# Windowed attention feeding two expert layers: q and k turned by VectorE, scores as two 64x64 tiles, and three output products moved

## What was changed

From the second batch on, q and k are loaded as 32-wide pieces (128-byte ones, eight DMAs for a pair of heads where there were four) such that VectorE's transpose of 32x32 blocks turns a whole 128x576 tensor in one instruction (`turn_qk`, eight in a batch). TensorE's transposes of q and k (`pe_use`) and the copies after them stay only in the first batch. In all batches `qT` holds the heads above one another without zeros, and a block's scores are two products of 64 rows and 64 columns of weights, one for each head. Dilated groups now take 128 rows of probabilities instead of 96. In the last batch the output products `pe_out` 0 to 4 stand later: only tile 0 is left before the logits; tile 1 follows them, and tiles 2, 3 and 4 stand in the routing, where two of six fillers fall away.

```diff
 def load_qk(sp, b, i):       # second batch on
-    sp.wait_ge(tr_done, b * TR + 4 * (i - 1))
-    sp.dma_start(t[:, :, h * DH:(h + 1) * DH], src[...].rearrange("o (p j) d -> p (o j) d", j=JT))
+    sp.wait_ge(qk_turned, turned_pairs(b, i - 2))
+    for e in range(2):
+        g = 2 * h + e
+        sp.dma_start(raw[s][n][UNIT * g:UNIT * (g + 1), :].rearrange("x (w e) -> x w e", e=UNIT),
+                     src[...].rearrange("o (w i) d -> i (o w) d", i=UNIT)[:, :, UNIT * e:UNIT * (e + 1)])
 def pe_scores(pe, b, G):
     for m, (blk, k0) in enumerate(blks):
-        last = pe.matmul(scores_bank(b, G)[0:M, m * nk:(m + 1) * nk], qT[s][:, blk * M:(blk + 1) * M],
-                         kT[s][:, k0:k0 + nk], start=True, stop=True)
+        q0 = blk * QUERIES[dil]
+        for h in range(2):
+            rows = slice(h * DH, (h + 1) * DH)
+            last = pe.matmul(scores_bank(b, G)[h * QROW:(h + 1) * QROW, m * nk:(m + 1) * nk],
+                             qT[s][rows, q0:q0 + QROW], kT[s][rows, k0:k0 + nk], start=True, stop=True)
 def pe_steady(pe, m, a):     # and the matching moves on DVE and ACT
-    pe_use(pe, m, a, 0, 0, 0)          # ... 16 of them
+def turn_qk(dve, b, i, n):   # eight in dve_steady
+    nc.vector.transpose(to, raw[s][n])  # dilated: the same with strided views
 def pe_last(pe, m):
     pe_logits(pe, m, None, 0)
-    pe_out(pe, m, None, 0, 16)
     ...
-    pe_out(pe, m, None, 1, 16)
+    pe_out(pe, m, None, 0)
     ...
-    pe_out(pe, m, None, 2, 16)
     ...
     pe_logits(pe, m, None, 4)
-    pe_out(pe, m, None, 3, 16)
+    pe_out(pe, m, None, 1)
 # routing
-    pe_out(pe, B - 1, None, NT - 1, TR)
+    pe_out(pe, B - 1, None, 2)
     product(3)
     ...
-    turn_wide(6)
+    pe_out(pe, B - 1, None, 3)
+    turn_wide(2)
+    pe_out(pe, B - 1, None, NT - 1)
+    turn_wide(2)
```

More of the change, by code:

```diff
@@ L35 @@
 SEQ = S // DILATION
+QROW = 64
 QCOLS = 2 * S
@@ L116, in build @@
         raw_all = sb("raw_all", [P, 4 * JT * 2 * DH])
-        raw = [[raw_all[0:QROWS, (2 * s + n) * JT * 2 * DH:(2 * s + n + 1) * JT * 2 * DH].rearrange(
-            "x (j c) -> x j c", j=JT) for n in range(2)] for s in range(2)]
+        raw = [[raw_all[:, (2 * s + n) * JT * 2 * DH:(2 * s + n) * JT * 2 * DH + S] for n in range(2)] for s in range(2)]
         raw_h = [[raw_all[0:QROWS, (2 * s + n) * JT * 2 * DH:(2 * s + n + 1) * JT * 2 * DH].rearrange(
@@ L274, in build @@
         q_zeroed = sem("q_zeroed")
+        qk_turned = sem("qk_turned")
         wor_t = sem("wor_t")
@@ L318, in build @@
         BLK = {False: plain_blocks(), True: dilated_blocks()}
-        ROWS = {False: 2 * QP, True: 2 * QD}
+        ROWS = 2 * QROW
+        QUERIES = {False: QP, True: QD}
         KEYS = {False: KP, True: KD}
@@ L336, in build, with moved_uses, turned_pairs @@
         USE_A = [1, 2, 2, 3]
-        def moved_uses(b, n):
+        def moved_uses(n):
             i, j = divmod(n, 4)
-            return b * 12 + 3 * i + USE_D[j], b * 12 + 3 * i + USE_A[j]
+            return 3 * i + USE_D[j], 3 * i + USE_A[j]
+        def turned_pairs(b, i):
+            return 2 * ((b - 1) * len(PAIRS) + i + 1)
         def moved_x(n, par):
@@ L349, in load_qk @@
             c, s = PAIRS[i][1], i % 2
-            if b > 0:
-                sp.wait_ge(tr_done, b * TR + 4 * (i - 1))
             for n, src in enumerate((q, k)):
-                t = raw[s][n]
-                for h in range(2):
-                    if b == 0:
+                if b == 0:
+                    for h in range(2):
                         to = raw_h[s][n] if i < 2 else raw_first[s][n]
@@ L359, in load_qk @@
                             "(p j) d -> p (j d)", j=JT)).then_inc((qk_loaded if i < 2 else qk_first_loaded)[s], 16)
-                        continue
-                    sp.dma_start(t[:, :, h * DH:(h + 1) * DH], src[bass.ds(b, 1), 2 * c + h].rearrange(
-                        "o (p j) d -> p (o j) d", j=JT)).then_inc(qk_loaded[s], 16)
+                    continue
+                if n == 0 and b == 1 and i < 2:
+                    sp.wait_ge(tr_done, TR + 4 * (i - 1))
+                elif n == 0:
+                    sp.wait_ge(qk_turned, turned_pairs(b, i - 2))
+                for h in range(2):
+                    for e in range(2):
+                        g = 2 * h + e
+                        sp.dma_start(raw[s][n][UNIT * g:UNIT * (g + 1), :].rearrange("x (w e) -> x w e", e=UNIT),
+                                     src[bass.ds(b, 1), 2 * c + h].rearrange("o (w i) d -> i (o w) d", i=UNIT)[
+                                         :, :, UNIT * e:UNIT * (e + 1)]).then_inc(qk_loaded[s], 16)
         def load_v(sp, b, i):
@@ L520, in _ @@
             pool.sem_inc(ident_ready, 1)
-            for band, nq, nk in ((band_p, QP, KP), (band_d, QD, KD)):
+            for band, nk in ((band_p, KP), (band_d, KD)):
                 fill(band[:, :, :], 0.0)
                 for j, more, shift in ((slice(0, 1), 1, 0), (slice(1, band.shape[1]), band.shape[1] - 1, WINDOW)):
-                    select(band[0:nq, j, :], [[0, more], [-1, nk]], shift, 1, ALU.is_ge, NEG)
-                    select(band[0:nq, j, :], [[0, more], [1, nk]], WINDOW - 1 - shift, -1, ALU.is_ge, NEG)
-                if nq == QP:
+                    select(band[0:QROW, j, :], [[0, more], [-1, nk]], shift, 1, ALU.is_ge, NEG)
+                    select(band[0:QROW, j, :], [[0, more], [1, nk]], WINDOW - 1 - shift, -1, ALU.is_ge, NEG)
+                if nk == KP:
                     pool.sem_inc(band_top, 1)
-            pool.dma_start(band_d[QD:2 * QD], band_d[0:QD]).then_inc(band_copied, 16)
+            pool.dma_start(band_d[QROW:2 * QROW], band_d[0:QROW]).then_inc(band_copied, 16)
             pool.wait_ge(band_copied, 16)
@@ L623, in _ @@
                     first_w2(a // 2)
+            pool.wait_ge(y_done, B * NT - 3)
+            first_w1(NBUF - 1)
             pool.wait_ge(y_done, B * NT)
-            first_w1(NBUF - 1)
             first_w2(NBUF - 1)
@@ L686, in keys, with x_free @@
             return min(S, T0[t] + P)
[L688 to L693, removed]
+        def x_free(pe, m, ys, late=0):
             if m is not None:
@@ L701, in x_free, with use_bank, pe_use @@
                     pe.wait_ge(proj_moved[0], m * NPROJ_B[0] + 5 + late // 2)
-        def use_bank(a, n):
-            return S2[1] if a == 0 and n % 2 == 1 else X
+        def use_bank(n):
+            return S2[1] if n % 2 == 1 else X
         def scores_bank(b, G):
             return S2[0] if b == 0 and G % 2 == 1 else SA
-        def pe_use(pe, m, a, n, ys, late=0):
-            if a is None:
-                return
+        def pe_use(pe, n):
             i, j = divmod(n, 4)
             s = i % 2
[L714 to L726, removed]
+            to = use_bank(n)
+            if n >= 2:
+                d, c = moved_uses(n - 2)
+                pe.wait_ge(use_moved_d, d)
+                pe.wait_ge(use_moved_a, c)
+            if j == 0:
+                pe.wait_ge((qk_loaded if i < 2 else qk_first_loaded)[s], 64)
             src_h = (raw_h if i < 2 else raw_first)[s][j // 2]
             for c in range(4):
[L729 to L736, removed]
+                for h in range(2):
+                    last = pe.matmul(to[h * DH:(h + 1) * DH, c * QROWS:(c + 1) * QROWS],
+                                     src_h[:, h, 4 * (j % 2) + c, :], ident[0:QROWS, 0:QROWS],
+                                     start=True, stop=True)
             last.then_inc(tr_done, 1)
@@ L749, in pe_scores @@
             s = i % 2
-            M, nk = ROWS[dil], KEYS[dil]
-            if g == 0:
-                d, c = moved_uses(b, 4 * i + 3)
+            M, nk = ROWS, KEYS[dil]
+            if g == 0 and b == 0:
+                d, c = moved_uses(4 * i + 3)
                 pe.wait_ge(use_moved_d, d)
@@ L755, in pe_scores @@
                 pe.wait_ge(q_zeroed, 2)
+            elif g == 0:
+                pe.wait_ge(qk_turned, turned_pairs(b, i))
             if b == 0:
@@ L986, in pe_first @@
         def pe_first(pe, a):
-            pe_use(pe, None, a, 0, 0)
-            pe_use(pe, None, a, 1, 0)
+            pe_use(pe, 0)
+            pe_use(pe, 1)
             pe_band(pe)
-            pe_use(pe, None, a, 2, 0)
-            pe_use(pe, None, a, 3, 0)
+            pe_use(pe, 2)
+            pe_use(pe, 3)
             turn_over(pe, O2, 1)
-            pe_use(pe, None, a, 4, 0)
+            pe_use(pe, 4)
             pe_scores(pe, a, 0)
-            pe_use(pe, None, a, 5, 0)
-            pe_use(pe, None, a, 6, 0)
+            pe_use(pe, 5)
+            pe_use(pe, 6)
             pe_scores(pe, a, 1)
-            pe_use(pe, None, a, 7, 0)
+            pe_use(pe, 7)
             pe_scores(pe, a, 2)
-            pe_use(pe, None, a, 8, 0)
+            pe_use(pe, 8)
             pe_scores(pe, a, 3)
             pe_probs(pe, a, 0)
-            pe_use(pe, None, a, 9, 0)
+            pe_use(pe, 9)
             pe_scores(pe, a, 4)
@@ L1007, in pe_first @@
```

(104 more changed lines are left out.)

130 lines of the change are left out of this document (36 added, 94 removed).

## What the kernel has to compute

```python
# q, k, v: (B=4, H=8, S=576, DH=64), all float32
scores = q @ k.T / 8                 # heads 0-3: each query sees the last 32 keys ("plain")
                                     # heads 4-7: the last 32 keys at stride 4 ("dilated")
x = softmax(masked scores) @ v       # (B, S, 512)
# layer 1: 4 experts, causal attention of width 64 each, the best two mixed per token
x = sum(gate[e] * (softmax(causal(x @ wq[e] @ (x @ wk[e]).T / 8)) @ (x @ wv[e])) @ wo[e])
# layer 2: logits = x @ w_gate; a token keeps the expert before it when x @ w_local >= 0,
# otherwise argmax(logits); out = p[e] * (relu(x @ w1[e]) @ w2[e]), 8 experts, F=1024
```

## The kernel as it stood

| what | value |
|---|---|
| time, median of 3 runs (lowest to highest) | 661.77 us (661.14 to 664.55) |
| the profiled execution: its time, and its span | 663.13 us, 661.3 us |
| PE, PEld, DVE, ACT busy over the span | 648.2, 479.1, 403.5, 395.9 us |
| chain that ended last: PE / DVE / issue | 94% / 3% / 1% |
| 160 to 240 us, one batch's period: PE, DVE, ACT busy | 79.5, 53.3, 49.1 us |
| there, DVE copies of the turned q and k (L1432, L1434) | 3.6 + 2.3 us, 12 copies |
| there, ACT copies of the turned q and k (L1442, L1444) | 3.2 + 1.5 us, 11 copies on record |
| there, values product with 64 columns of weights (L804), 80x48 | 96 records, 4.4 us |
| hardware DMA queue q1 | 79136 packets, 24.5% of 16 engines' span |

### One profiled run, no edit

How to read it: one execution, slowest core, us unless ns; L and a number is a source line. 1 busy time by engine, 2 the same in 40 slices (tenths; PEclk the granted TensorE clock), 3 DMA queues, 4 the chain that set the end, 5 groups by cost and what they waited for, 6 DMA issues and landing times.

```text
span 661.3 us, 23265 instructions
## 1 busy us (share of the span) xinstructions
PE 648.2 (98%) x8569; PEld 479.1 (72%) x8569; DVE 403.5 (61%) x1051; ACT 395.9 (60%) x938; POOL 217.4 (33%) x225
## 2 busy tenths in 40 slices
PE   9999999999999999999999989999999999999996
PEld 7888777787777877776564657777777777777774
DVE  4854898258882598724557765555555555555553
ACT  4853688346873478713551356666766667666672
POOL 4510001000010000100003546757656556566663
PEclk9999999999999999999998999999999999999999
DMA  8795126511274210600105218361351781111110
GB/s 173 169 222 122 38 63 183 141 45 40 54 205 119 57 38 6 188 20 0 41 33 214 91 30 284 102 232 48 121 197 40 284 285 48 36 40 29 36 44 23
DMA packets 87527, 68.46 MB, mean 104 GB/s; under 512 B 70184, under 2 KB 70716, under 8 KB 87472
## 3 DMA queue, kind: packets, MB, share of 16 engines
q1 hardware_dynamic: 79136, 44.73, 24.5%
q0 software_dynamic: 8336, 23.01, 10.4%
HBM read 196.63 MB, written 10.35 MB: 313 GB/s over the span
## 4 chain that ended last, share of the span: by engine, by line
PE 94%; DVE 3%; issue 1%; POOL 0%; SPq 0%; DVEq 0%; ACT 0%; POOLq 0%; DMA 0%
PE bank L1351 20%; PE bank L1383 20%; PE bank L843 10%; PE bank L839 6%; PE bank L764 5%; PE bank L938 5%; PE bank L922 4%; PE bank L804 4%; PE bank L893 4%; PE bank L864 3%; PE bank L777 3%; PE bank L735 2%; PE bank L742 2%; PE bank L731 2%; PE bank L869 1%; PE bank L957 1%
## 5 line engine op out<-in xcount | busy, mean ns | idle before, releaser
L642 POOL DMA_INDIRECT qT<-mixture_rows,idx x86 | 132.8, 1544 | 54.3 <-issue 22.4
L1351 PE MATMUL bank<-raw_all,qT 128*32 128x256 f32 x2560 | 146.5, 379 | 0.5 <-DVE qT L2463 0.5
L1383 PE MATMUL bank<-stage_b,kT 128*32 128x256 f32 x2496 | 142.9, 379 | 1.5 <-DVE kT L2467 1.5
L1351 PEld LDWEIGHTS bank<-raw_all,qT 128*32 128x32 f32 x2560 | 99.4, 110 | 39.5 <-DVE qT L2463 1.0
L1383 PEld LDWEIGHTS bank<-stage_b,kT 128*32 128x32 f32 x2496 | 97.7, 110 | 38.6 <-DVE sm L2471 1.9
L1537 ACT COPY stage_b<-w_all 128x2048 f32 x39 | 74.1, 1900 | 33.5 <-PE bank L1383 33.5
L1537 ACT COPY raw_all<-w_sb 128x2048 f32 x40 | 76.0, 1900 | 6.8 <-DVE tab_i L2355 1.8
L1888 DVE COPY raw_all<-w_sb 128x2048 f32 x40 | 49.3, 1233 | 45.9 <-ACT qT L1834 45.1
L1888 DVE COPY stage_b<-w_all 128x2048 f32 x39 | 47.8, 1226 | 44.5 <-PE bank L1383 43.9
L655 POOL DMA_INDIRECT out_dram<-sm,idx_out x43 | 49.7, 1156 | 63.5 <-DVE sm L2471 45.2
L843 PE MATMUL bank<-stage_b,w_all 128*128 128x288 f32 x256 | 68.5, 413 | 0.0
(11 more groups left out here) (240 smaller groups left out, 989.9 us busy)
## 6 DMA issues: line engine op xcount, KB each, us to landing
w_sb<-in_moe_w_dram SPq DMA_DIRECT2D x38, 2048.0 KB
w_all<-in_moe_w_dram SPq DMA_DIRECT2D x38, 2048.0 KB
w_sb<-in_moe_w_dram POOLq DMA_DIRECT2D x12, 512.0 KB, 4.8
w_all<-in_moe_w_dram POOLq DMA_DIRECT2D x12, 512.0 KB, 4.9
mixture_rows<-y_sb SPq DMA_DIRECT2D x16, 256.0 KB, 2.4
raw_all<-in_q_dram SPq DMA_DIRECT2D x28, 144.0 KB
raw_all<-in_k_dram SPq DMA_DIRECT2D x28, 144.0 KB
v_dil<-in_v_dram SPq DMA_DIRECT2D x42, 80.0 KB, 3.4
```

The lines of the kernel that those rows point to most:

```text
L642: pool.indirect_dma_start(out=x_all[:, s % XBUF, u * P:(u + 1) * P], out_offset=None, in_=pieces_of_rows, in_offset=bass.IndirectOffsetOnA ...
L1351: last = pe.matmul(h[u][j * UNIT:(j + 1) * UNIT, 0:F // PIECES_X].rearrange("x (b l) -> x b l", b=NF), x[:, (u * NC + c) * UNIT:(u * NC + ...
L1383: last = pe.matmul(y[j * UNIT:(j + 1) * UNIT, 0:DW], x[:, (u * NF + n) * UNIT:(u * NF + n + 1) * UNIT], w[:, n, h * DW:(h + 1) * DW], star ...
```

## Timing with the edit

New time over old: 0.9949, so faster.

| what | before | after |
|---|---|---|
| time, median of 13 runs each (lowest to highest), us | 661.88 (661.14 to 664.55) | 658.75 (656.31 to 663.08) |
| ratio to before, 95% interval | | 0.9949 (0.9932 to 0.9967) |
| the profiled execution: time, span, us | 663.13, 661.3 | 657.87, 656.0 |
| steady period, first of two (start of tile 4's output product to the next), us | 81.27 | 79.76 |
| last row of logits starts at, us | 346.12 | 339.11 |

The kernel became faster by 0.5%, or 3.1 us, where 16.3 us were forecast. The profiled execution of after is one of its faster ones and that of before one of its slower ones, so their spans differ by 5.3 us. The parts of that: 1.4 us up to the first mark, 1.5 and 1.7 us in the next two batches, 2.4 us in the last batch, 2.1 us given back in the routing, 0.4 us in the experts.

A forecast was written before the change was run, and what follows sets the result against it. TensorE was taken to bound the kernel, as far as VectorE lets its period shrink. From 661.8 us, 13 us (steady batches, after waits) and 3 us (last batch) gave 645.8; predicted 645.5 us, range 638 to 655.

The forecast's parts named there:

- The transposes: Steady batches: 64 transposes (7.0 us busy) leave TensorE; as rows overlap, about 5 us a batch, 15 us in all.
- The scores: Steady batches: four 64-column records cost no more than two weight-load-bound ones, saving 1.5 us a batch, 5 us in all.
- The tiles side by side: Rival: each block's two 64x64 products run one after the other, adding some 5 us a batch, about 668 us; slower: 0.05.
- VectorE: Dense stretch: drops 5.9 us of copies, takes 6.4 us of transposes; waits on it lose a third of the gain.
- The wider dilated probabilities: Steady batches: dilated probabilities of more rows give back 0.3 us a batch.
- The output products held back: Last batch: two output products, about 1.7 us each, move from before the logits into a 6.2 us hole, saving 3 us.

## Afterwards

### Why the forecast had the direction right and the size five times too large

The forecast was 645.5 us, within 638 to 655; the kernel took 658.75 us, where the kernel before took 661.88. The main cause of the small gain lies in the steady batches: turning q and k on VectorE takes 4.95 us of TensorE's time out of each, but the 64x64 score tiles that come with it, with the wider dilated probabilities that they need, cost 1.84 us and the fuller VectorE 1.42 us. The tiles alone, put into the kernel before, made it slower by 0.9% (668.4 us), a batch 83.11 us long in place of 81.27. By these terms a batch should shrink by 4.95 - 1.84 - 1.42 = 1.69 us; it shrank by 1.51, to 79.76. Beside this, what holding back the last batch's output products earned was given back before the experts started.

- **The transposes: right.** The forecast counted 5 us a batch, less than their 7.0 us of busy time, because their records overlap. Charged from start to start they held 4.95 us.
- **The scores: the step that failed.** The forecast held that the scores were bound by the loading of 128 or 96 columns of weights, took 0.046 us as the price of a record with 64 columns, and expected 1.5 us saved a batch. That price came from a product that moves 48 columns. Charged from start to start, records with 64 columns of weights took 0.034, 0.040, 0.047 and 0.054 us where they moved 48, 64, 80 and 96 columns: the price follows what is moved. (In busy time, as the forecast reckoned, the tiles' records took 0.053 and 0.061 us.) It also set that price against the 9.9 us of busy time of the scores before, whose records overlap; it had allowed for such overlap only with the transposes. Charged from start to start the scores before held 8.35 us a batch, and the two tiles of two records each came to 8.39 us. Left out altogether was the way into a group of tiles, whose first weight load waits behind the 128-row product ahead of it: over the whole changed kernel the loader stood idle ahead of the scores for 11.2 us, 38 times, against 2.3 us, 3 times, before. With the wider dilated probabilities, the tiles made a batch 1.84 us longer where the forecast had them and the probabilities at 1.2 us shorter. That is 3 us in each of three batches, the largest part of the miss.
- **The tiles side by side: right.** The strongest way to the slower side, the two tiles of a block one after the other and 668 us, did not come true; the scores' own time would have grown. The 288-wide products took 0.247 us a record, 0.86 ns a column; at that rate, an estimate, 80 and 96 columns cost 0.069 and 0.082 us. The tiles' records took less, 0.047 and 0.054, so those of a block overlapped; the 128-row records before took more, 0.087 and 0.116, so something other than the columns moved did hold them, as the forecast read it. But two records of tiles, 0.094 and 0.108 us, cost about what one record of these did, so nothing was saved. That 668 us is nearly the time of the tiles alone is chance, since the reason was another.
- **VectorE: right in kind, near in size.** The forecast let a third of the gain, about 6 us over the kernel, be lost to waits on it. With the turns cut from 576 to 32 columns a batch took 78.34 us in place of 79.76, which makes 4.3 us over three batches, and TensorE's gaps in one fell from 1.43 to 0.22 us. The eight turns took 7.7 us rather than 6.4: the dilated ones, which write to columns 144 apart, took 1.15 us each and the plain ones 0.77.
- **The wider dilated probabilities: too small.** The forecast allowed 0.3 us a batch. With the tiles taken out of the changed kernel again, turning the windowed probabilities still took 0.69 us more than before, 0.54 of it in the dilated blocks.
- **The output products held back: earned, then given back.** The forecast counted 3 us for moving two products from ahead of the logits into a hole in the routing. The last logits did come 2.5 us sooner than in the changed kernel with this part undone, but that kernel took 658.2 us, no more than the 658.75. Products held back store their rows later, and the change also starts a weight load earlier (which of the two matters was not tried apart); the last five stores ran beside 4 MB of weights, two of them took about 6 us, and the first gather of the experts waits for the last. With those weights cut to a small part the stores landed in 2.0 and 2.5 us in place of 3.2 and 4.7 (medians by size), the wait of 1.40 us ahead of the first expert product was gone, and the kernel took 655.2 us; half of the 3.11 us by which its experts began sooner after the logits, 1.55 us, was a higher granted clock in its profile. The forecast asked whether TensorE had a hole for the products, and not who reads what they write.

One thing stays open. The profiled executions on which these terms rest are 5.3 us apart in span, the medians 3.1 us. The changed kernel's runs lie between 656.31 and 663.08 us, those of the kernel before between 661.14 and 664.55; what makes the changed one scatter more was not tried. The mean granted clock does not order its runs: it was 1.000 at 661.40 us and 0.998 at 656.31.

### What to carry to other kernels

Price a small tile from a row that moves as many columns, and count the way into each short group of another tile shape: fourteen such groups a batch, set among 128-row products and with the padding that they need, turned a reshaping that looked free into 1.84 us of loss. Where a bundle takes work off the bottleneck and puts it on an engine that is already 90% busy in that stretch, measure its parts apart: the turns without the tiles were worth 2.5 us a batch, and the tiles took 1.0 us of it away. Before a product is held back into a hole, follow its result to the last reader, and look at which transfers run beside it.

### What the runs showed of the hardware that was not expected

- A VectorE transpose of 128x576 float32 took 0.77 us from contiguous to contiguous and 1.15 us from contiguous to columns 144 apart.
- The first weight load of a group of 64x64 tiles did not run under the 128-row product ahead of it; the loader stood idle for 0.34 us in the timeline shown, and as long ahead of a group of 64 rows and 128 columns of weights.
- The output product just behind the last logits took 3.0 to 3.7 us in the profiles of five kernels and 1.96 us in those of three others, though TensorE was busy without a gap just ahead of it (5.00 of 5 us from 335 to 340 us in the changed kernel, 10.00 of 10 us from 335 to 345 us in the kernel before). The granted clock was 0.83 over 345 to 350 us in the kernel before and 0.66 over 340 to 345 us in the changed one, against 1.00 over 340 to 345 us in the one with the third expert's weights kept small, which had 1.96 us: part of the stretch ran at the lower of the two levels, 1.2 GHz in place of 2.4. It came and went between kernels whose work there was the same.
